# Two low-part operations of VectorE moved ahead within quads 3 and 5 of a gated feed-forward stage

### Which function is being tuned?

```python
def _moe_ref(x, w_gate, w_val, w_out):      # x 2304 x 512, w_gate and w_val 512 x 1536, w_out 1536 x 512
    gate = 1.0 / (1.0 + np.exp(-(x @ w_gate)))
    val = x @ w_val
    return (gate * val @ w_out).astype(np.float32)

def reference(**kwargs):
    ...
    attn_out = _attn_ref(**attn_kwargs)     # batch 4, 8 heads, 576 rows, head size 64
    B, H, S, D = attn_out.shape
    x = np.ascontiguousarray(attn_out.transpose(0, 2, 1, 3)).reshape(B * S, H * D)
    return _moe_ref(x=x, **moe_kwargs)
```

### What was edited?

In VectorE's program the loop over `low_wo` moves from the end of a quad's work to right behind `sum_block(n - 1, "12")`, the third block sum that VectorE makes in a quad. `WO_LOW` is unchanged, so it acts in quads 3 and 5 of the 36 only.

```diff
                 if inside:
                     sum_block(n - 1, "12")
+                for f in WO_LOW.get(n, ()):
+                    low_wo(f)
                 if values:
                     hidden(n - 1, "12")
                     low_h(n - 1, "21")
...
                     low_h(n - 1, "12")
                 if n < QUADS - 1:
                     low_w(n + 1, "B22")
-                for f in WO_LOW.get(n, ()):
-                    low_wo(f)
                 if n % PHQ == PHQ - 1:
                     sum_block(n, "22")
                     hidden(n, "22")
```

### What does the profiler show before the change?

How to read it: one execution, slowest core, us unless ns; L and a number is a source line. 1 busy time by engine, 2 the same in 40 slices (tenths; PEclk the granted TensorE clock), 3 DMA queues, 4 the chain that set the end, 5 groups by cost and what they waited for, 6 DMA issues and landing times.

```text
span 763.5 us, 14723 instructions
## 1 busy us (share of the span) xinstructions
PE 737.0 (97%) x5104; PEld 604.1 (79%) x5104; DVE 508.6 (67%) x1082; ACT 459.0 (60%) x939; POOL 354.2 (46%) x483
## 2 busy tenths in 40 slices
PE   7788999999999999999989999999999999999998
PEld 4336777777777767679878998999899889989996
DVE  6996777777777777756950787687068677714851
ACT  6996676776767767657632674375166437615720
POOL 0003454454457787884627562655055265603500
PEclk9999999999999999999999999999999999999999
DMA  6898133232262332113330124222011412200102
GB/s 165 195 217 174 48 80 78 66 77 71 63 200 70 81 77 50 33 44 127 111 110 1 56 83 140 82 60 80 1 57 56 165 59 81 76 8 29 55 4 80
DMA packets 92953, 63.16 MB, mean 83 GB/s; under 512 B 60496, under 2 KB 86224, under 8 KB 92880
## 3 DMA queue, kind: packets, MB, share of 16 engines
q1 hardware_dynamic: 92448, 62.13, 29.7%
q10 hardware_dynamic: 432, 0.09, 0.1%
HBM read 42.15 MB, written 9.44 MB: 68 GB/s over the span
## 4 chain that ended last, share of the span: by engine, by line
PE 84%; DVE 9%; issue 3%; ACT 3%; DMA 1%; POOL 0%; ACTq 0%; DVEq 0%; POOLq 0%
PE f_ps L1421 20%; PE z_ps L1350 18%; PE v_ps L1312 10%; PE y_ps L1350 9%; PE so_ps L1248 7%; DVE feats L942 6%; PE x_ps L1350 4%; PE ty_ps L1261 4%; PE tx_ps L1273 3%; PE so_ps L1243 2%; ACT probs L769 1%; PE tx_ps L1290 1%; PE v_ps L1192 1%; PE ty_ps L1202 1%; PE tx_ps L1278 1%
## 5 line engine op out<-in xcount | busy, mean ns | idle before, releaser
L1350 PE MATMUL z_ps<-xc,wc 128*128 128x384 f32 x864 | 165.3, 336 | 0.2
L588 POOL TENSOR_SCALAR probs<-probs,recip 128x512 f32<-128x512 f32 x128 | 89.2, 697 | 152.3 <-DVE recip L996 152.3
L1350 PEld LDWEIGHTS z_ps<-xc,wc 128*128 128x128 f32 x864 | 150.6, 188 | 3.8 <-ACT keep L796 1.9
L769 ACT ACTIVATE probs<-neg_scores,neg_max 128x576 f32<-128x576 f32 x144 | 111.1, 771 | 61.5 <-DVE neg_max L976 61.5
L976 DVE CUSTOM_DVE_ANT_0 neg_scores<-so_ps,bias 128x576 f32<-128x576 f32 x128 | 91.9, 755 | 3.7 <-PE so_ps L1231 3.2
L614 POOL TENSOR_TENSOR wc<-t_raw,wc 128x512 fp32r<-128x512 f32 x37 | 49.1, 1326 | 88.5 <-ACT wc L788 88.5
L1421 PE MATMUL f_ps<-wo_h,h_h 128*128 128x512 f32 x216 | 85.2, 394 | 2.8 <-issue 2.8
L1350 PE MATMUL y_ps<-xc,wc 128*128 128x384 f32 x432 | 86.7, 335 | 1.0 <-DVE sig L1052 0.5
L1421 PE MATMUL f_ps<-wo_l,h_h 128*128 128x512 f32 x216 | 84.9, 393 | 0.0
L1421 PE MATMUL f_ps<-wo_h,h_l 128*128 128x512 f32 x216 | 84.8, 393 | 0.0
L796 ACT ACTIVATE keep<-z_ps 128x384 f32<-128x384 f32 x108 | 52.9, 490 | 52.4 <-PE z_ps L1350 51.3
(11 more groups left out here) (124 smaller groups left out, 1491.2 us busy)
## 6 DMA issues: line engine op xcount, KB each, us to landing
w_stage<-in_w_gate SPq DMA_DIRECT2D x18, 512.0 KB, 3.6
w_stage<-in_w_val SPq DMA_DIRECT2D x18, 512.0 KB, 3.5
bias<-bias_rows SPq DMA_DIRECT2D x12, 576.0 KB, 6.5
out<-out_sb SPq DMA_DIRECT2D x18, 256.0 KB, 2.0
q_raw<-in_q SPq DMA_DIRECT2D x32, 128.0 KB, 2.8
k_raw<-in_k SPq DMA_DIRECT2D x32, 128.0 KB, 2.6
v_main<-in_v SPq DMA_DIRECT2D x32, 128.0 KB, 2.3
x_whole<-attn_transposed SPq DMA_DIRECT2D x9, 384.0 KB, 4.9
```

The source lines that it names most:

```text
L588: nc.gpsimd.tensor_scalar(row[:, 0:NT * P], row[:, 0:NT * P], by, 1.0, ALU.mult, ALU.mult).then_inc(normed, 1)
L769: nc.scalar.activation(probs[s % RING][:, place, :], neg_scores[:, place, :], ACT.Exp, bias=neg_max[:, stat(s, place)], scale=-1.0, accum_ ...
L1350: last = nc.tensor.matmul(quad_ps[bank][n % 2][:, 0:CH], wc[:, n % 2, wl, W_PARTS.index(wp), t, :], xc[:, X_PARTS.index(x), xl, t, :], sta ...
```

### How long did it take before?

| | |
|---|---|
| time, median of 3 runs | 765.59 us (764.82 to 766.67) |
| the profiled execution | 765.62 us, span 763.5 us |
| PE (TensorE matmul) busy | 737.0 us (97%) |
| DVE (VectorE) busy | 508.6 us (67%) |
| ACT (ScalarE) busy | 459.0 us (60%) |
| POOL (GpSimd) busy | 354.2 us (46%) |
| chain of work that ended last | PE 84%, DVE 9%, issue 3%, ACT 3%, DMA 1% |

### What was expected?

Where the change acts, TensorE was taken as the bound. The terms -2.3 (wait), -1.4 (clock) and +0.2 (quad 3) sum to -3.5 us, about 762.1 us, range 760.6 to 764.2.

### Did it help?

Change in run time: -0.44%.

| | before | after |
|---|---|---|
| time, median of 9 runs | 765.64 us (764.82 to 768.87) | 762.86 us (761.74 to 764.05) |
| profiled execution: time, span | 765.62 us, 763.5 us | 762.79 us, 760.7 us |
| PE busy | 737.0 us | 736.6 us |
| DVE busy | 508.6 us | 509.9 us |

The ratio of the times is 0.9956, 95% interval 0.9942 to 0.9970: 0.3 to 0.6% faster, or 2.3 to 4.4 us, about 3.4 us by the ratio. The means of the nine runs, 766.10 and 762.71 us, differ by as much; the medians differ by 2.8 us.

A forecast was written before the change was run, and what follows sets the result against it.

The forecast's parts named there:

- The wait that ends last: Before the first output matmul at 389.03: VectorE's low parts 2 and 3, ending at 388.92, release TensorE after 2.83 us idle.
- The end of the moved operations: Quad 5: start at 383.51, end at 385.0 to 387.0, TensorE's gap 0 to 0.9 us, 1.9 to 2.8 us back.
- The clock: First output matmuls, at granted clock 0.51 until 392.5: with a gap below 1 us, 1.4 to 1.6 us mostly return.
- Quad 3: B1 low part of quad 4 slips, TensorE waits some 0.7 us; the 0.48 us pause goes; net 0.2 us lost.
- Nothing given back later: Behind the first output matmuls: the prediction's sum holds no term for a later loss.

### Why was the prediction right?

The main cause: the first output matmul waits for four low parts of w_out, and in the kernel before the last two of them ended 2.7 us after TensorE had run dry. Made ahead of VectorE's other work of quad 5, they let TensorE start with a gap of 0.66 us instead of 2.83, and the clock no longer falls in that gap. Measured from a common point ahead of the change, the program is 3.63 us shorter; by times 762.86 us against 765.64, ratio 0.9956 (0.9942 to 0.9970), about 3.4 us. Forecast were 762.1 us and a gain of 3.5, as the sum of 2.3 us of wait and 1.4 us of clock won and 0.2 us lost in quad 3. These terms came out at 2.16, 1.59 and 0.11 us: the mechanism was right in all three, and the misses in their sizes nearly cancel.

Where a time is set against the kernel before below, that kernel took 766.61 us (median of 21) in the runs beside it.

- **The wait that ends last** was forecast to be VectorE's low parts 2 and 3, though the profile gave the gap's releaser only as "issue": they ended at 388.92, TensorE started at 389.03. Right. With the gap filled by 14 matmuls whose result nothing reads, and nothing moved, the profile names VectorE's `low_wo`, which makes these low parts, as the releaser; and with the move in quad 5 alone, the program from that common point is as short as with both (391.76 and 391.75 us), at 762.69 us, ratio 0.9951 (0.9938 to 0.9963).
- **The end of the moved operations** was forecast at 385.0 to 387.0 on the scale of the trace of before, hence a gap of 0 to 0.9 us and 2.3 us back. They ended at 387.70 in a trace that runs 0.94 us later at this point, so at 386.8; the time from P7 of quad 5 to the first output matmul fell by 2.16 us. Right, and near the unfavourable end, since the pair took 3.35 us and not 1.28. The hold by GpSimd was the reason for giving a range, and it is shown: with one of GpSimd's two neighbouring operations held back until the pair was done, the pair took 2.23 us and the gap closed. In the changed kernel the two parts take 1.65 and 1.78 us, where one alone takes 0.68, and each ends about 0.55 us after one of GpSimd's operations, which end at 385.45 and 387.16. The Trainium skill, "SBUF — State Buffer", section "SBUF: two separate sides", says that VectorE and GpSimd share a port pair as "an exclusive lock, not a bandwidth split", also for a VectorE operation with two SBUF inputs against a GpSimd one that reads SBUF; by that rule, the traces agree: the loser's time grows by about the other's remaining time.
- **The clock** was forecast to give 1.4 us. The first 12 output matmuls took 4.41 us before and 2.82 after, so it gave 1.59. Right, but the term was a little small: it took the time from 389.03 to 392.52 for nine matmuls, and these are the starts of the first and the ninth, eight spacings. Eight at 0.23 us make 1.84, and 3.49 less that is 1.65 and not 1.4. That this belongs to the idle time, and not to the transfers of some 320 GB/s beside the matmuls, is shown by the kernel before with its gap filled: the wait was as long, the transfers as fast, the clock 1.00, the 12 matmuls 2.86 us, the time 765.30 us against 766.61 (ratio 0.9984, 0.9974 to 0.9994). With the move in quad 3 alone, which leaves the gap, the clock was still 0.50 between 393 and 394 us, when the transfers had fallen to 4 GB/s. The Trainium skill, "TensorE: Matmul & The Clock Gate", section "Part 1: The HAM clock gate", says that "the default state is throttled, and activity releases the throttle"; this case's traces fit: 2.83 us without a matmul was followed by the 1.2 GHz level in both traces that have such a gap, and 0.66 us was not.
- **Quad 3** was forecast to lose 0.2 us: a wait of 0.7 us for the B1 low part of quad 4, against the 0.48 us pause that goes. The low part slipped as forecast, to 369.8 on the scale of the trace of before, the profile shows the wait as 0.53 us, and the loss was 0.11 us. Right in kind, a little too large: 0.7 is the wait from start to start (0.69 measured: 1.73 us between 368.95 and 370.68 instead of 1.04), and the 0.48 of the old pause is its idle time as the profile shows it, which is 0.64 from start to start (1.68 between 371.24 and 372.92). Measured alike, the two pauses differ by 0.05. The block sum that ended the old pause came 1.7 us earlier and not 1, because the pair of low parts took 1.92 us at its new place and not 2.92; that changed nothing, as 1 was enough. The move in quad 3 alone took 767.03 us against 766.61, ratio 1.0009 (0.9997 to 1.0021). This half of the change is worth nothing: it only puts one wait for VectorE in place of another.
- **Nothing given back later** was taken for granted, since TensorE is busy without a pause in nearly all of what follows. From P4 of quad 5 to the end the program took 370.06 us before and 370.07 after.

Not settled: why single executions reach the feed-forward part up to 1 us apart. The shift arises ahead of the changed instructions, and not at one place: in the trace of the changed kernel between 8 and 12 us, where TensorE's first 32 matmuls of the attention's bias took 3.52 us against 2.42, and with the move in quad 3 alone at 325 us, at a wait of 0.90 us that the kernel before does not show there. Not settled either is why the low clock set in 1.3 us later with the move in quad 3 alone.

### What carries over to other kernels?

When the engine that bounds the kernel stands idle for a last operand, look in the queue of the engine that makes it for work that could stand behind it; the place is free if what is put back has slack, as in quad 5, and worthless if its reader is the same bound engine half a microsecond later, as in quad 3. Count an idle gap of TensorE by its length and by the granted clock of the matmuls in the microseconds behind it: here the second was 1.6 us on top of 2.2. Where the gap itself has to stay, matmuls whose result nothing reads can fill it: 14 of them here saved 1.57 us by the trace (ratio 0.9984). Before an operation of VectorE from SBUF moves, see what GpSimd does at its new place, since a hold there can more than double its time, as here from 1.28 to 3.35 us.

### What did the runs show of the hardware that was not expected?

- The same gap of 2.83 us was followed by the low clock at once in the kernel before (granted clock 0.51 in 389.00 to 391.00 us, the first matmul at 389.03), but with the move in quad 3 alone only 1.3 us after the outputs had begun (matmuls 0.23 us apart from 390.29, 0.43 apart from 391.51). It cost there 1.3 us of the 12 matmuls (394.07 - 389.98 = 4.09, against 2.82) and went on into P4, which makes about 1.6 us in all, as much as in the kernel before.
- GpSimd's operations are held by VectorE too: its `low_wo` took 1.30 us in the kernel before and 1.74 us in the changed one, where it started at 385.42 and a VectorE operation ahead of it ended at 386.00.
